# The eighth matmuls of a unit's gate and value products as two matmuls of 64 rows, one in each half of the array

### What is the reference?

```python
def _moe_ref(x, w_gate, w_val, w_out, rms_g):          # x: 1536 x 320, w_gate, w_val: 320 x 1536
    rms = np.sqrt(np.mean(x * x, axis=-1, keepdims=True) + 1e-06)
    xn = x / rms * rms_g
    g = xn @ w_gate
    silu = g * (1.0 / (1.0 + np.exp(-g)))
    val = xn @ w_val
    return (silu * val @ w_out).astype(np.float32)

def _moe2_ref(x, w_gate, w_val, w_out):                # the same shapes, no norm, a sigmoid for the gate
    gate = 1.0 / (1.0 + np.exp(-(x @ w_gate)))
    val = x @ w_val
    return (gate * val @ w_out).astype(np.float32)
```

### What was edited?

In the units of 512 tokens, the eighth matmuls of the gate and of the value products (x_lo's tail, 128 rows each) leave their groups. In their place stand two matmuls of 64 rows, right after one another, between the gate's and the value's other seven: the gate's in rows 0 to 63 of the array, the value's in rows 64 to 127. The value's one opens the sum in `v_ps`, the gate's one closes that in `g_ps`. So that the rounded tail weights lie in the lower rows for the gate and in the upper rows for the value, the factor `tail_w` has two columns, and ScalarE rounds the tail's weights in two instructions in place of one for each of the 24 weight slices. The wait on `hid_done` (the unit before has been read out of `v_ps`) moves ahead of the pair. Units of 256 tokens keep eight matmuls each.

```diff
-                nc.scalar.activation(w_tail[:].bitcast(F32R), raw[:, :, 2], ACT.Copy,
-                                     scale=gain_tail[:] if n < NF else tail_w).then_inc(gv_rounded, 1)
+                for i in range(2):
+                    ins = nc.scalar.activation(w_tail[:, i].bitcast(F32R), raw[:, i, 2], ACT.Copy,
+                                               scale=(gain_tail if n < NF else tail_w)[:, i:i + 1])
+                ins.then_inc(gv_rounded, 1)
...
-                          (w[:, 4], x_hi[:, 2, cols]), (w[:, 4], x_lo[:, 2, cols])]
+                          (w[:, 4], x_hi[:, 2, cols])]
+                if size < TB:
+                    passes.append((w[:, 4], x_lo[:, 2, cols]))
+                opened, closed = size == TB and which == 1, size == TB and which == 0
                 for i, (lhsT, moving) in enumerate(passes):
-                    mm = pe.matmul(ps[:, 0:size], lhsT, moving, start=(i == 0), stop=(i == len(passes) - 1))
+                    mm = pe.matmul(ps[:, 0:size], lhsT, moving, start=(i == 0 and not opened),
+                                   stop=(i == len(passes) - 1 and not closed))
+                return mm
+
+            def last_rows(f, start):
+
+                cols = slice(start, start + TB)
+                mm = pe.matmul(g_ps[:], wgv[f][0:R, 0, 4], x_lo[0:R, 2, cols], start=False, stop=True)
+                pe.matmul(v_ps[:], wgv[f][R:P, 1, 4], x_lo[R:P, 2, cols], start=True, stop=False)
                 return mm
...
-                hidden(g_ps, 0, f, start, size).then_inc(g_done, 1)
+                mm = hidden(g_ps, 0, f, start, size)
+                if size == TB:
+                    need(pe, hid_done, u)
+                    mm = last_rows(f, start)
+                mm.then_inc(g_done, 1)
...
-                need(pe, hid_done, u)
+                if size < TB:
+                    need(pe, hid_done, u)
```

More of the change, by code:

```diff
@@ L153, in build @@
         w_tail = sb("w_tail", [P, 2, P])
-        gain_col = sb("gain_col", [P, 4])
-        tail_w = gain_col[:, 3:4]
-        gain_tail = sb("gain_tail", [P, 1])
+        gain_col = sb("gain_col", [P, 5])
+        tail_w = gain_col[:, 3:5]
+        gain_tail = sb("gain_tail", [P, 2])
         att = ExitStack()
@@ L406, in _ @@
             pool.wait_ge(gain_done, 1)
-            nc.gpsimd.tensor_tensor(gain_tail[:], gain_col[:, 2:3], tail_w, ALU.mult).then_inc(gain_done, 1)
+            nc.gpsimd.tensor_scalar(gain_tail[:], tail_w, gain_col[:, 2:3], None, ALU.mult).then_inc(gain_done, 1)
             weigh_k(0)
@@ L1175 @@
     gain = weights["moe_rms_g"]
-    low_half = np.repeat(np.float32([0.0, 1.0]), R)
+    halves = np.repeat(np.eye(2, dtype=np.float32), R, axis=0)
     data = {
@@ L1179 @@
         "fi_in": np.tile(np.stack([f_gate.reshape(BH, CH, L), i_gate.reshape(BH, CH, L)], axis=1), (2, 1, 1, 1)),
-        "gains": np.stack([gain[0:P], gain[P:2 * P], np.tile(gain[2 * P:DM], 2), low_half], axis=1),
+        "gains": np.stack([gain[0:P], gain[P:2 * P], np.tile(gain[2 * P:DM], 2), halves[:, 1], halves[:, 0]], axis=1),
         "const": constants(), "eye": np.eye(P, dtype=np.float32), "masks": mask_factors(),
```

### What did one profiled run look like?

One profiled execution on the slowest core, in us unless ns is written; L12 is line 12 of the kernel. 1 busy time (PEld: TensorE's weight loads), 2 busy tenths in 40 slices (PEclk: granted clock), 3 DMA queues, 4 the chain that ended last, 5 costly groups with the idle time before them and its releaser, 6 DMA issues.

```text
span 477.2 us, 8589 instructions
## 1 busy us (share of the span) xinstructions
PE 456.2 (96%) x3448; PEld 373.0 (78%) x3450; DVE 227.5 (48%) x432; ACT 179.1 (38%) x371; POOL 57.2 (12%) x92
## 2 busy tenths in 40 slices
PE   8698879999999999999999999999999999999996
PEld 4487877888787888878888888888888888888884
DVE  5878478687474645545555552222322222322222
ACT  6655545354344323255454552222322222322222
POOL 4444146223101111000000000000000000000000
PEclk9989889999999999999999999999999999999999
DMA  7846133315220200002332000000100000100001
GB/s 230 267 143 196 39 94 117 107 63 176 60 59 14 71 3 0 1 14 75 114 95 80 1 0 1 1 0 2 38 17 1 0 1 0 56 0 0 1 1 55
DMA packets 13319, 26.16 MB, mean 55 GB/s; under 512 B 1760, under 2 KB 6688, under 8 KB 13280
## 3 DMA queue, kind: packets, MB, share of 16 engines
q1 hardware_dynamic: 12832, 25.47, 17.1%
q10 hardware_dynamic: 448, 0.15, 0.1%
HBM read 23.65 MB, written 1.97 MB: 54 GB/s over the span
## 4 chain that ended last, share of the span: by engine, by line
PE 85%; DVE 5%; issue 4%; ACT 3%; POOL 2%; ACTq 0%; POOLq 0%; DVEq 0%
PE front L1024 53%; PE early_pair L1072 6%; PE early_pair L1074 6%; PE early_pair L1073 6%; PE middle L1080 3%; PE middle L1081 3%; PE middle L986 2%; PE late_pair L971 1%; PE late_pair L991 1%; PE middle L1012 1%; DVE hid L816 1%; PE late_pair L1000 1%; DVE x_lo L772 1%; ACT hid_hi L545 0%; DVE hid L807 0%
## 5 line engine op out<-in xcount | busy, mean ns | idle before, releaser
L1024 PE MATMUL front<-x_hi,gv_split 128*128 128x512 f32 (+1 forms) x770 | 244.0, 384 | 7.4 <-DVE x_lo L772 3.6
L1024 PE MATMUL front<-x_lo,gv_split 128*128 128x512 f32 (+1 forms) x462 | 174.4, 379 | 0.0
L1024 PEld LDWEIGHTS front<-x_hi,gv_split 128*128 128x128 f32 x770 | 144.2, 191 | 36.3 <-issue 5.6
L545 ACT ACTIVATE hid_hi<-hid 128x512 fp32r<-128x512 f32 (+1 forms) x77 | 46.6, 605 | 152.1 <-DVE hid L820 90.5
L1024 PEld LDWEIGHTS front<-x_lo,gv_split 128*128 128x128 f32 x462 | 88.6, 192 | 15.3
L820 DVE TENSOR_TENSOR hid<-hid,front 128x512 f32<-128x512 f32 x48 | 33.0, 687 | 135.0 <-PE front L1024 135.0
L538 ACT ACTIVATE hid<-front 128x512 f32<-128x512 f32 (+1 forms) x77 | 43.5, 565 | 104.2 <-PE front L1024 104.1
L827 DVE TENSOR_TENSOR hid_lo<-hid,hid_hi 128x512 fp32r<-128x512 f32 (+1 forms) x77 | 51.2, 666 | 42.3 <-ACT hid_hi L545 41.5
L1072 PE MATMUL early_pair<-hid_hi,wo_split 128*128 128x512 f32 (+1 forms) x154 | 58.7, 381 | 0.3 <-DVE hid_lo L827 0.3
L1073 PE MATMUL early_pair<-hid_lo,wo_split 128*128 128x512 f32 (+1 forms) x154 | 58.3, 378 | 0.0
L1074 PE MATMUL early_pair<-hid_hi,wo_split 128*128 128x512 f32 (+1 forms) x154 | 58.3, 378 | 0.0
(11 more groups left out here) (118 smaller groups left out, 364.2 us busy)
## 6 DMA issues: line engine op xcount, KB each, us to landing
gv_raw<-wgv SPq DMA_DIRECT2D x24, 384.0 KB, 3.1
kv_sb<-kv SPq DMA_DIRECT2D x12, 328.0 KB, 4.7
qk_sb<-qk SPq DMA_DIRECT2D x24, 160.0 KB
wo_raw<-wo SPq DMA_DIRECT2D x24, 160.0 KB, 3.1
gate<-og SPq DMA_DIRECT2D x12, 160.0 KB, 3.2
outT<-y_out SPq DMA_DIRECT2D x6, 256.0 KB, 2.0
outT<-y_tail SPq DMA_DIRECT2D x3, 128.0 KB, 2.3
fi_row<-fi_in SPq DMA_DIRECT2D x1, 160.0 KB, 3.4
```

The costliest lines, as they stand in the source:

```text
L545: nc.scalar.activation(hid_hi[j][:, 0:size], hid[j][:, 0:size], ACT.Copy).then_inc(hi_done, 1)
L1024: mm = pe.matmul(ps[:, 0:size], lhsT, moving, start=(i == 0), stop=(i == len(passes) - 1))
```

### What were the times without the change?

| what | value |
|---|---|
| time, median of 3 runs | 478.69 us (478.05 to 479.76) |
| the profiled execution's own time | 478.97 us |
| its span | 477.2 us |
| TensorE matmuls (PE) busy | 456.2 us, 96% of the span, 3448 instructions |
| TensorE weight loads (PEld) busy | 373.0 us, 78%, 3450 instructions |
| VectorE (DVE) busy | 227.5 us, 48% |
| ScalarE (ACT) busy | 179.1 us, 38% |
| chain of work that ended last | PE 85%, DVE 5%, issue 4%, ACT 3% |

### What did the forecast say?

TensorE was taken as the bound. Streaming would save 15.3 us, but gaps of 0.10 and 0.11 us per unit cancel that; a further 0.11 us in each of 67 units adds 7 us, giving 486 us, range 470 to 493.

### Faster or slower?

Slower: a run takes 2.9% more time than it did.

| what | before | after |
|---|---|---|
| time, median of 4 runs each, taken together | 478.37 us | 493.35 us |
| ratio, 95% interval | | 1.0291 (1.0258 to 1.0324) |
| span of the profiled execution | 477.2 us | 490.4 us |
| one unit of 512 tokens, late in the run | 5.520 us | 5.723 us |

The account below looks back on a forecast made before the run.

Parts of the forecast that it names:

- What bounds it: In the stages the change touches, TensorE alone sets the pace; ScalarE's second rounding and the earlier hid_done wait cost nothing.
- The saving: In each of 67 units, two 64-row matmuls side by side stream in 0.23 us instead of 0.46, saving 15.3 us.
- The loss at the passes: Around each unit's pair, changing between full and half rows loses 0.10 and 0.11 us, plus an estimated 0.11 us more.
- the gaps around the attention's scores: Before and after the scores, matmuls start 0.33 and 0.34 us after full ones instead of 0.23: 0.10 and 0.11 lost.
- a tie: With the two gaps the pair was said to cost 0.44 us against 0.46 for two full matmuls, no gain.
- the first gap: Before the scores, the next matmul starts 0.33 us after the full one instead of 0.23, so 0.10 us lost.
- The extra term of 0.11 us: At the pair, the array emptying behind its last columns and the second half's unhidden weight load: estimated 7 us over 67 units.
- The other side: At the pair, half-array loads and matmuls continue under full ones, saving nearly 15.3 us: about 464 us; chance of faster 0.25.

### Why was the prediction right in its direction and short by half?

**The main cause.** In these traces TensorE did not load weights for the pair's tiles of 64 rows under a matmul of 128 rows, nor the other way round. A pass to half rows costs about 0.20 us (0.09 us in which nothing is loaded after the last stream, and 0.11 us of a load that nothing hides), a pass back as much (0.09 to 0.10 and 0.11). So a unit pays 0.40 us to save a stream of 0.23 us. In the 60 units that pass there and back the loss is 0.15 to 0.21 us each, and over all 67 it is 11.5 us. With both halves issued as full matmuls in the same places, everything else of the change kept, a unit late in the run took 5.520 us as before, against 5.723 us in the changed kernel; with the halves apart, so that each unit passes twice, it took 6.293 us and the kernel 530.9 us.

**What bounds it** (right). The forecast held that TensorE alone sets the pace of the units, and that the earlier wait on the unit before and ScalarE's second rounding cost nothing there. With full matmuls in the pair's places, which keeps both, late units were as long as before. The whole time of that kernel, 481.7 beside 479.7 us, leaves 0 to 3 us that may be lost in the early stage. The changed kernel is 13 to 15 us slower, also more than the 11.5 us of its units. In both a lower mean granted clock accounts for about 1 us, as an estimate from how the runs of the kernel before spread with their clock. It isn't settled whether the earlier wait and the second rounding have a share in the rest, some 0.6 to 0.8 us by the means of the runs.

**The saving** (right). The forecast took two halves side by side to stream in the time of one full matmul, 67 x 0.23 = 15.3 us saved. The two start 3 ns apart in the trace, leaving the value's half out altogether brought only 2.7 us, and issuing the pair twice added 14.6 us, or 0.24 us in a late unit, one stream.

**The loss at the passes** (right in kind, too small). The forecast read 0.10 and 0.11 us off the gaps around the attention's scores, and put 0.11 us on top for the array's emptying and the second half's load; net of the saving it had 0.11 us for a unit, 7 us in all, and 486 us. (It called 0.44 us a tie with the 0.46 us of two full matmuls; by its own terms the pair costs 0.55 us, 0.09 us net.) The pair took 0.63 us in place of 0.46, 0.17 net, and with some 0.02 to 0.03 us that the value's later matmuls lose, 0.203 us in a late unit. The term that was too small is the pass to half rows, because the first gap was read as a whole pass. At the scores the first short matmul's start stands beside its own load's, 187.77 and 187.76 us, so the 0.10 us ends before that load. The load's own open time comes after it, hidden from the eye among 32 short matmuls: 0.055 us there, with 64 columns (the next loads start at 187.82 us), and 0.11 us with the pair's 128. The extra term of 0.11 us was to cover the array's emptying behind the pair and the second half's load. The emptying alone takes most of that, 0.09 to 0.10 us, and the second half's load costs nothing: both loads start at 353.83 us, and what lies open is the 0.11 us that they share. In the other direction the forecast was too large: it let all 67 units pay, while seven stand ahead of an attention stage of 64 rows and lose nothing.

**The other side** (did not come). A time of about 464 us needed loads that go on under matmuls of the other shape, with the gaps at the scores a matter of their short matmuls. With matmuls of 512 columns on both sides of each pass the gaps stayed: the load queue idled 0.36 us under the full matmul ahead of the pair, and 0.24 us under the pair.

The measured 493.35 us lies 0.35 us above the forecast range of 470 to 493 us. By the ratio to the kernel before, 1.0291, the 478.69 us that the forecast started from become 492.6 us, just inside it; the forecast's increase of 7 us is about half of the measured one.

### What carries over to other kernels?

A few matmuls of fewer rows, packed side by side between full ones, have to save more than the pass there and back costs, here 0.40 us or nearly two matmuls of 512 columns. One packed pair a unit loses. Within its shape each further pair costs one stream (a unit with two pairs took 5.960 us), so that two pairs in a row would about tie with the four full matmuls that they stand for (5.520 + 2 x 0.23 = 5.98 us) and a longer row would win. That is an estimate: no run set four full matmuls beside two pairs. A pair that stands next to a stage of 64 rows adds one pass and not two, and there it cost nothing. To read the price off a profile that has such a pass somewhere, add up four things: the idle time ahead of the load and the open load itself, in each direction. A matmul whose start stands beside its own load's, and which lasts longer than its neighbours by the length of a load, has not begun to stream where its row says so.

### What did the runs show that was not expected?

A change between full and half rows is not the only one that stops the loads. In seven units of the changed kernel the pair stands right before an attention stage that also works on 64 rows, in tiles of 64 columns. The timeline of PE there, before and then after:

```profile
193.06 0.84 PE L1024 MATMUL front<-x_hi,gv_split 128*128 128x512 f32 x3
193.74 0.39 PE L1024 MATMUL front<-x_lo,gv_split 128*128 128x512 f32 x1
194.06 1.07 PE L986 MATMUL middle<-kv_sb,prob 64*64 64x42 f32 x30
```

```profile
196.40 0.84 PE L1030 MATMUL front<-x_hi,gv_split 128*128 128x512 f32 x3
197.17 0.50 PE L1037 MATMUL front<-x_lo,gv_split 64*128 64x512 f32 x1
197.17 0.50 PE L1038 MATMUL front<-x_lo,gv_split 64*128 64x512 f32 x1
197.60 1.07 PE L989 MATMUL middle<-kv_sb,prob 64*64 64x42 f32 x30
198.45 0.26 PE L994 MATMUL late_pair<-state,qk_sb 40*64 40x42 f32 x2
```

From the pair to the first matmul of the 64x64 tiles it is 0.43 us, as long as to a full one. Not every change of the weights' shape costs that: the 40*64 weights of L994 follow at 198.45 with no gap, while the 64*64 matmuls start about 0.03 us apart.

These units also count the passes once more. Before, TensorE goes from full rows to the 64x64 tiles and back to full rows; after, it goes over the pair, which is one pass more. From the gate's seventh matmul (the third of the "x3") to the attention's first it takes 193.52 to 194.06, 0.54 us, before, and 196.86 to 197.60, 0.74 us, after. The 0.20 us more is one pass, and the value's products are a matmul of 0.23 us shorter, so that the unit loses nothing.

The granted clock in the first stage differs from run to run by more than some of the differences that one would like to read. Busy times from 8 to 20 us, of the kernel before, and then of the kernel with the pair as full matmuls (the clock is the third number from the right):

```profile
8.00:20.00 12.00, 9.62 (x225) 6.62 (x227) 10.96 (x27) 7.82 (x22) 4.97 (x11) 1.00 0.89 295
```

```profile
8.00:20.00 12.00, 10.46 (x221) 7.77 (x220) 8.87 (x23) 6.20 (x16) 5.18 (x10) 0.72 0.86 275
```

The clock is 1.00 in the one and 0.72 in the other, which is TensorE at half its 2.4 GHz for part of the stretch. By the end of its first unit that run is 2.5 us behind, by the end of the thirteenth 3.9 us, and not a tenth more for the remaining 64. For a difference in the units, the length of a late unit is therefore the better measure than the time of one execution.
